# One queue reordered and the opening rearranged in a fused attention, SoLU and expert kernel

### What is the reference?

```python
# attention: batch 4, 8 heads, 768 positions, head_dim 64; chunks of 32 see 16 before, 8 after, 8 memory keys
for c in range(nc):
    ...
    scores = scale * np.matmul(q_c, k_full.transpose(0, 1, 3, 2))
    scores = scores - np.max(scores, axis=-1, keepdims=True)
    a = np.exp(scores)
    a = a / (np.sum(a, axis=-1, keepdims=True) + 1e-09)
    out[:, :, c_start:c_end] = np.matmul(a, v_full)
# SoLU: x is 3072 x 512, w_in 512 x 1024, w_out 1024 x 512
h = x @ w_in
e = np.exp(h - np.max(h, axis=-1, keepdims=True))
solu = h * (e / (np.sum(e, axis=-1, keepdims=True) + 1e-09))
ln = (solu - mu) / np.sqrt(var + 1e-06) * g_ln
x = ln @ w_out
# experts: 8 of them, w1 512 x 1024, w2 1024 x 512
e_idx = np.argmax(x @ w_gate, axis=1)
out[mask] = gate_w[mask, None] * eom[mask, e, None] * (np.maximum(x[mask] @ w1[e], 0.0) @ w2[e])
```

### What does the change do?

On the queue of SyncE the transfers of block 3's probabilities move ahead of the loads of block 5's q and k and of block 4's v. TensorE opens with 130 products of a 128x128 tile of ones, in bf16, whose result nobody reads: 30 before the first scores, 20 before the second, 80 before the first transpose. Block 0's product with w_in runs in one piece, ahead of the transpose of block 1's probabilities. The gates' product (`fold_quarters`) moves from before block 1's product with w_in to between its first chunks. The lists of ScalarE and VectorE are reordered to fit.

```diff
@@ SyncE
             quads_u(At(0, 1))
+            quads_p(At(0, 3))
             load_qk(At(0, 5))
             load_v(At(0, 4))
-            quads_p(At(0, 3))
             store(At(0, 0))
@@ ScalarE
-            high_weights(range(0, 1))
             exp_scores(At(0, 0))
-            high_weights(range(1, 3))
+            high_weights(range(0, 2))
             copy_probsT(At(0, 0))
             exp_scores(At(0, 1), prob_start)
             high_x(At(0, 0))
-            high_weights(range(3, 4))
+            high_weights(range(2, 4))
             act.wait_ge(late_in_s, 32)
             high_weights(range(4, 6))
             copy_probsT(At(0, 1))
+            exp_h(At(0, 0))
+            high_x(At(0, 1))
             high_weights(range(6, 7))
-            high_x(At(0, 1))
-            exp_h(At(0, 0))
-            copy_parts()
             square_u(At(0, 0))
             high_u(At(0, 0))
+            copy_parts()
+            exp_scores(At(0, 2))
             high_weights(range(7, 8))
-            exp_scores(At(0, 2))
@@ VectorE
             shift_max(At(0, 1), prob_start)
+            low_x(At(0, 0))
             low_w_in(2)
-            low_x(At(0, 0))
             ...
             h_max(At(0, 0))
+            weigh_h(At(0, 0))
             low_x(At(0, 1))
-            solu(At(0, 0))
+            centre_h(At(0, 0))
             softmax_a(At(0, 2))
+            low_u(At(0, 0))
+            softmax_b(At(0, 2))
             scale_fold()
-            low_u(At(0, 0))
             low_fold()
-            softmax_b(At(0, 2))
@@ TensorE
+            def unused_products(n):
+                for _ in range(n):
+                    mm(y_ps[:, 0:P], ones_bf[:, :], ones_bf[:, :], start=True, stop=True)
+
+            pe.wait_ge(const_s, 1)
+            unused_products(30)
             scores(At(0, 0))
+            unused_products(20)
             scores(At(0, 1), h_ps)
+            unused_products(80)
             pe.wait_ge(const_in_s, 16)
             probs_turn(At(0, 0))
             attention(At(0, 0))
             pe.wait_ge(masked_s, 2)
-            product_in(At(0, 0), range(0, 1))
-            product_in(At(0, 0), range(1, 2))
+            for k in range(KD):
+                product_in(At(0, 0), range(k, k + 1))
             pe.wait_ge(pT_s, 1)
             probs_turn(At(0, 1), prob_start)
-            product_in(At(0, 0), range(2, 3))
-            product_in(At(0, 0), range(3, 4))
             attention(At(0, 1))
             scores(At(0, 2))
-            fold_quarters()
             product_in(At(0, 1), range(0, 1))
             u_turn(At(0, 0))
+            fold_quarters()
+            product_in(At(0, 1), range(1, 2))
             fold_sum()
             scores(At(0, 3))
-            product_in(At(0, 1), range(1, KD))
+            product_in(At(0, 1), range(2, KD))
```

More of the change, by code:

```diff
@@ L1056, in centre_h @@
                 nc.vector.tensor_scalar(to, of, stat[:, 1:2], stat[:, 2:3], ALU.mult, ALU.add).then_inc(u_s, 1)
-            def solu(b):
-                weigh_h(b)
-                centre_h(b)
             def low_x(b):
```

### Where does the old version spend its time?

The page is one execution under the profiler, slowest core; times in us unless marked ns, Lnnn a source line. Parts: engine busy times, 40 slices in busy tenths (PEclk is TensorE's granted clock), DMA queues, the critical chain, the costliest instruction groups (busy, mean ns, idle before and its releaser), DMA issues.

```text
span 717.2 us, 16011 instructions
## 1 busy us (share of the span) xinstructions
PE 680.4 (95%) x4932; PEld 584.7 (82%) x4933; DVE 480.7 (67%) x777; ACT 350.0 (49%) x783; POOL 181.6 (25%) x376
## 2 busy tenths in 40 slices
PE   2897999999999999999999989999999999999985
PEld 2677889989989989989987868888888888888873
DVE  5686788888888888887736556336575748484332
ACT  3654466666656656655424444325363636352220
POOL 3120443553411111111301322222213223131221
PEclk9997999999999999999999999999999999999998
DMA  8914897798676676642254759536968687733320
GB/s 320 323 35 108 214 226 209 190 218 203 162 192 153 159 191 149 161 126 76 61 188 132 242 161 249 138 81 157 244 164 248 193 211 184 210 83 83 84 62 22
DMA packets 65699, 118.58 MB, mean 165 GB/s; under 512 B 8702, under 2 KB 41726, under 8 KB 65536
## 3 DMA queue, kind: packets, MB, share of 16 engines
q1 hardware_dynamic: 43872, 84.62, 43.7%
q10 hardware_dynamic: 15840, 16.52, 10.0%
q0 software_dynamic: 5952, 16.98, 7.7%
HBM read 73.78 MB, written 14.09 MB: 123 GB/s over the span
## 4 chain that ended last, share of the span: by engine, by line
PE 85%; DVE 5%; DMA 3%; ACT 2%; issue 2%; SPq 1%; ACTq 1%; POOLq 0%; DVEq 0%
PE banks L1399 76%; PE banks L1435 4%; PE banks L1417 2%; PE banks L1548 2%; DMA r_quads<-r_sb 1%; ACT prob L697 1%; DMA q_sb<-q_t 1%; DMA prob_quads<-prob 1%; DVE uT_lo L1012 1%; ACTq L808 1%; DVE smax L989 1%; DVE banks L1017 1%; DVE banks L982 1%; DVE hmax L1029 0%; PE banks L1571 0%
## 5 line engine op out<-in xcount | busy, mean ns | idle before, releaser
L1399 PE MATMUL banks<-slots_hi_lo,rT_hi 128*128 128x512 f32 x464 | 147.3, 399 | 2.0 <-DVE rT_lo L1213 2.0
L1399 PE MATMUL banks<-slots_hi_lo,xsT_hi 128*128 128x512 f32 x464 | 125.6, 393 | 2.7 <-DVE xsT_lo L1203 2.5
L1399 PEld LDWEIGHTS banks<-slots_hi_lo,xsT_hi 128*128 128x128 f32 x464 | 87.6, 190 | 22.0 <-issue 3.7
L1399 PEld LDWEIGHTS banks<-slots_hi_lo,rT_hi 128*128 128x128 f32 x464 | 85.7, 190 | 19.2 <-issue 2.4
L1399 PE MATMUL banks<-slots_hi_lo,rT_lo 128*128 128x512 f32 x232 | 91.4, 394 | 0.0
L1399 PE MATMUL banks<-wout_hi,uT_hi 128*128 128x264 f32 x384 | 82.8, 297 | 4.3 <-DVE probT L1008 3.1
L1399 PE MATMUL banks<-wout_hi,uT_lo 128*128 128x264 f32 x384 | 79.1, 288 | 0.0
L1399 PE MATMUL banks<-wout_lo,uT_hi 128*128 128x264 f32 x384 | 79.1, 288 | 0.0
L1213 DVE TENSOR_TENSOR rT_lo<-banks,rT_hi 128x1024 fp32r<-128x1024 f32 x29 | 35.5, 1225 | 58.5 <-ACT rT_hi L819 56.9
L1203 DVE TENSOR_TENSOR xsT_lo<-banks,xsT_hi 128x512 fp32r<-128x512 f32 x30 | 20.6, 688 | 78.8 <-ACT xsT_hi L779 75.1
L1399 PE MATMUL banks<-slots_hi_lo,xsT_lo 128*128 128x512 f32 x232 | 72.2, 393 | 0.0
(11 more groups left out here) (179 smaller groups left out, 1165.7 us busy)
## 6 DMA issues: line engine op xcount, KB each, us to landing
raw_w<-experts SPq DMA_DIRECT2D x56, 512.0 KB, 3.9
r_quads<-r_sb ACTq DMA_DIRECT2D x104, 128.0 KB
u_quads<-u_sb SPq DMA_DIRECT2D x88, 128.0 KB, 3.4
v_sb<-v_win SPq DMA_DIRECT2D x24, 384.0 KB, 5.0
k_sb<-k_win SPq DMA_DIRECT2D x22, 384.0 KB, 3.9
prob_quads<-prob SPq DMA_DIRECT2D x63, 128.0 KB, 3.8
x_rows<-x SPq DMA_DIRECT2D x24, 264.0 KB, 2.1
q_sb<-q_t SPq DMA_DIRECT2D x24, 256.0 KB, 3.4
```

Source lines behind the costliest of these rows:

```text
L1399: ins = mm(o, lhs, rhs(part, k, n), start=(k == first and lhs is not None and part == 0 and parts == (0, 1)), stop=(k == final and parts = ...
```

### How fast was the old version?

| what | value |
|---|---|
| device time, median of 3 | 716.45 us |
| the profiled execution: its own time; its span | 719.13 us; 717.2 us |
| busy: TensorE matmul (PE), weight load (PEld) | 680.4 us (95%), 584.7 us (82%) |
| busy: VectorE, ScalarE, GpSimd | 480.7, 350.0, 181.6 us |
| granted TensorE clock, mean over the span | 0.986 |
| `PEclk` in the first eight of 40 slices (17.9 us each) | 9 9 9 7 9 9 9 9 |
| chain of waits, share of PE | 85% |
| transfers `prob_quads<-prob`: number, size, median us from issue to landing | 63, 128 KB, 3.8 |

### Faster or slower?

The edit hardly moved the run time (-0.35%).

The changed kernel takes 714.49 us (median of 20 executions, 711.66 to 717.23) against 717.13 us for the kernel before (20 executions, 714.54 to 718.54). The ratio is 0.9965, 95% interval 0.9954 to 0.9977: 2.5 us faster by the ratio, or 1.6 to 3.3 us (the two medians lie 2.6 us apart). The prediction was 709.5 us, with a range from 706.5 to 713.5.

A forecast was written before the change was run, and what follows sets the result against it. TensorE was taken as the bound, busy 95% of the span and carrying 85% of the chain of waits. The terms 1.7 + 4 + 1.2 = 6.9 us gave 709.5 us, range 706.5 to 713.5.

The forecast's parts named there:

- The wait of block 3: Block 3: with its transfers issued ahead of the loads, TensorE's idle time falls from 3.14 to about 1.5 us, gaining 1.7 us.
- The clock after this wait: From 64 to 72 us, after block 3's idle time: clock expected to stay up instead of 0.50, worth 4 us.
- The opening: Start of the kernel: unused products raise the clock early, block 0's SoLU moves forward; counted as 1.2 us gained.
- a head start of 2.5 us: Opening: transpose, attention and first chunks shrink by about 2.5 us, and block 0's SoLU moves forward by as much.
- 1.9 us for the gates' product: Opening: the gates' product, which filled an idle stretch before 33.83 us, now stands on the path with about 1.9 us.
- the idle stretches that remain belong to other chains and keep their length: Rest of the kernel: TensorE's other idle stretches were claimed not to change; no term in the sum.
- a gain at block 3 lasts to the end: Whole span: TensorE is busy 95% and carries 85% of the chain, so early losses are mostly lost at the end.

### Why the direction was right and the size wrong

The change made the kernel 2.5 us faster by the ratio (717.13 to 714.49 us, 0.9965, interval 0.9954 to 0.9977); 6.9 us were forecast. **The main cause of the gain is the order on SyncE's queue:** with only the transfers of block 3's probabilities moved ahead of the loads the kernel took 714.40 us, ratio 0.9962, and with only the opening changed 717.63 us, ratio 1.0007.

**The wait of block 3 (1.7 us forecast): right.** TensorE's idle time for the transposed probabilities fell from 3.14 to 1.34 us. The transfers took a median of 5.7 us from issue to landing behind the loads and 4.1 us ahead of them, beside being issued 1.6 us sooner. The page "DMA: Bandwidth & Descriptors" of the Trainium skill, section "Queues, rings and completion order", says that each DMA engine takes up what one issuing engine gave it in order, though a later piece may finish first; these two medians agree with that.

**The clock after this wait (8 us at half clock, counted as 4 us): the step that failed, twice over.** First, it was sized by one traced execution. That one took 719.13 us, 2.7 us above the median known then (716.45), and had 20.4 us at half clock in total. Timed executions of the same kernel average 14.4 us, those with the transfers moved 11.2 us. The 3.2 us between them are at most 1.6 us of time. A sum of terms taken from the slow execution was subtracted from the median of faster ones. Second, time at half clock was taken to be lost one for two. When TensorE's 3.14 us wait was filled with unused products, so that the clock held and the wait stayed, block 4's attention came only 1.4 us earlier than with 10.2 us at half clock, where one for two gives 5.1. The kernel took 718.33 us, 0.23% slower (0.07% to 0.39%). The faster TensorE waited 1.24 us at block 3's attention, a wait that half clock had hidden, and 1.58 us at block 4's, and the clock fell after that. Of the second wait 1.1 us come with the filling itself: in all four kernels with a filled gap, and in no other, a load on the instruction queue falls among block 2's transposing transfers, and VectorE gets them that much later (that the load is the cause is argued, not tested). Without this the 10.2 us would be worth about 2.5 us (an estimate), still half of what was counted.

**What the prediction did not see: the transfers have a second reader of their end.** Block 4's exponentials on ScalarE overwrite the probabilities that the transfers read, and waited 3.76 us for them, with the splitting of block 1's transposed SoLU result (`high_u`, `low_u`) and block 3's attention behind. After the change ScalarE waits 0.87 us there, for VectorE. Between the trace with the filled wait and those with the earlier transfers lie 3.8 us: 1.6 us are TensorE's earlier start behind the transposed probabilities, and 0.9 us this way (measured by putting `high_u` ahead of the exponentials in the kernel with the filled wait). Some 1.1 us are the cost of the filling just named, which leaves about 2.7 us for the transfers.

**The opening (1.2 us forecast): wrong, nothing is left of it (ratio 1.0007, 0.9994 to 1.0020).** The forecast's own terms, a head start of 2.5 us less 1.9 us for the gates' product, give 0.6 us and not 1.2. In the trace the head start was even larger, 3.3 us at block 1's first product. The gates' product took 1.85 us of it, as forecast. The missing term is 1.4 us: block 0's work is done earlier, but block 1's inputs come from VectorE and ScalarE, so TensorE idles for 2.22 us, and its clock falls for the next products. The sentence that "the idle stretches that remain belong to other chains and keep their length" failed here: moving work forward opened a new one. The unused products by themselves are worth 1.4 us in the new order (ratio 0.9984 without them, 0.9965 with them) and nothing in the old one (0.9978 with, 0.9962 without), so they do no more than pay for the new order. Nor do they hold the clock each time: in four of the seven traces with them it fell at 17 to 20 us all the same, and the first pair of block 0's product took 1.19 us again.

**That a gain at block 3 lasts to the end: right for the traces before and after, but not always.** From block 4's attention to the end the span is 635.0 us before and 635.3 us after. It is 636.3 us with the transfers moved alone, where the clock fell from 412 to 420 us, and 636.7 us with the wait filled, where it fell from 81.8 to 85.2 us.

**What stays open.** The three traced executions of the kernel before took 718.3 to 719.1 us, 1.7 to 2.1 us above the medians of the timed ones beside them; the traced ones of the changed kernel and of the moved transfers took 714.06 and 714.32 us, at or below theirs. So traces show 4 to 5 us of gain and timed executions 2.5. The longer time at half clock goes with it, but what makes a traced execution of the kernel before fall longer was not found. Tracing does not slow every kernel: with the transfers moved and the unused products added, the traced execution (713.01 us) was the fastest of twelve. That the kernel with the filled wait is 1.2 us slower than the kernel before fits the 1.1 us of late transfers and the later fall of the clock, but neither was taken away by itself.

### What carries over to other kernels?

Hold a traced execution's own time against the median before taking a term from it: what varies between executions, the clock above all, is to be sized by the mean of many (their mean granted clock is enough), not by the one that was traced. And compare it only between kernels with the same opening: the record of the clock does not show a slow start. Half clock after a wait costs its share only if nothing else would have held TensorE in that stretch; follow the other engines' next waits first. Instructions that are put in to measure something are not free of side effects either: look whether transfers far behind them land later. And when a transfer is moved, list all who wait for its end, also those who want to overwrite its source.

### What did the runs show of the hardware?

The granted clock in the profile's rows does not show a slow start: it stands at 1.00 for the first 60 us of the kernel before, while the first pair of block 0's products took 1.19 us and a later pair of the same kind 0.70 us.

Holding the clock up with unused products was cheap (30 took 3.38 us, 80 took 4.64 us) but not a gain in itself: in two kernels the clock then fell 20 to 50 us later, after the next wait of 1.6 us (in a third it did not, after 1.59 us). TensorE's wait of 1.34 to 1.36 us at block 3 was followed by no fall there in nine traces, one of 3.0 to 3.1 us by a fall in all five, and those of 1.4 to 1.9 us at block 5's attention only in some (at 92.7 us with `turn_p` moved, not in the kernel after). Executions of one program differ by up to 5.6 us in time and from 5.7 to 17.2 us at half clock (20 executions of the changed kernel). The page "TensorE: Matmul & The Clock Gate" of the Trainium skill, section "Part 1: The HAM clock gate", calls the length of the slow start of a kernel "run-variable". The traces show the same of a fall in the middle of one: 10.2, 10.2 and 6.8 us at half clock after the same 3.1 us wait. The Trainium skill's account on that page that idling lowers the clock and activity restores it agrees as well: 0.50 from 64 to 72 us after 3.14 us of idling, 1.00 in the same stretch after 1.34 us.
